# Moving the rank-32 mixer's projections and first tiles across the border between attention and the mixer

**Trace summary.** The page is one execution under the profiler, slowest core; times in us unless marked ns, Lnnn a source line. Parts: engine busy times, 40 slices in busy tenths (PEclk is TensorE's granted clock), DMA queues, the critical chain, the costliest instruction groups (busy, mean ns, idle before and its releaser), DMA issues.

```text
span 642.1 us, 9533 instructions
## 1 busy us (share of the span) xinstructions
PE 591.2 (92%) x3238; PEld 519.6 (81%) x3239; DVE 270.3 (42%) x566; ACT 241.5 (38%) x401; POOL 126.7 (20%) x130
## 2 busy tenths in 40 slices
PE   2899998899999999999999999745999999999995
PEld 1899996599899989998998999634787887888884
DVE  5366666544422122212212111684837168456321
ACT  4688875332211111121101111504736277447121
POOL 7979840000000000000000000001421222122121
PEclk9799999999999999999999999955999999999999
DMA  7687621342201000100001030415957259470110
GB/s 274 261 277 297 236 80 55 123 153 98 66 33 50 1 1 0 51 1 0 1 1 49 4 128 0 163 58 181 324 216 262 81 161 361 135 268 29 49 43 26
DMA packets 24708, 73.79 MB, mean 115 GB/s; under 512 B 2863, under 2 KB 3391, under 8 KB 24672
## 3 DMA queue, kind: packets, MB, share of 16 engines
q1 hardware_dynamic: 21584, 65.37, 28.9%
q0 software_dynamic: 2672, 7.62, 3.5%
q10 hardware_dynamic: 416, 0.33, 0.2%
HBM read 67.02 MB, written 7.34 MB: 116 GB/s over the span
## 4 chain that ended last, share of the span: by engine, by line
PE 83%; DVE 7%; issue 4%; POOL 3%; ACT 1%; ACTq 1%; DMA 1%; DVEq 0%; POOLq 0%
PE bank L461 62%; PE bank L1214 4%; PE bank L1226 3%; PE bank L1248 3%; PE bank L1247 2%; DVE wbuf L609 2%; PE bank L935 2%; PE bank L505 2%; PE bank L524 1%; POOL bias L1463 1%; PE bank L533 1%; PE bank L908 1%; PE bank L874 1%; POOL k_parts L1456 1%; DMA xs<-mixed,take 1%
## 5 line engine op out<-in xcount | busy, mean ns | idle before, releaser
L461 PE MATMUL bank<-uT,wbuf 128*128 128x384 f32 x768 | 144.9, 337 | 1.4 <-DVE uT L694 1.4
L461 PE MATMUL bank<-wbuf,hid 128*128 128x512 f32 x576 | 145.1, 396 | 0.0
L461 PEld LDWEIGHTS bank<-uT,wbuf 128*128 128x128 f32 x768 | 136.2, 188 | 6.9 <-DVE uT L694 1.6
L729 DVE SCALAR_TENSOR_TENSOR hid<-bank,hid 128x384 fp32r<-128x384 f32 x64 | 35.7, 558 | 208.4 <-ACT hid L671 208.4
L461 PEld LDWEIGHTS bank<-wbuf,hid 128*128 128x128 f32 x576 | 106.0, 188 | 20.6 <-issue 0.8
L671 ACT ACTIVATE hid<-bank 128x384 fp32r<-128x384 f32 x64 | 31.5, 492 | 226.1 <-PE bank L461 226.1
L461 PE MATMUL bank<-wbuf,xT 128*128 128x512 f32 x360 | 90.9, 403 | 1.7 <-DVE xT L1024 1.7
L461 PE MATMUL bank<-wbuf,hT 128*128 128x512 f32 x360 | 89.8, 398 | 2.4 <-DVE hT L1042 2.2
L461 PEld LDWEIGHTS bank<-wbuf,xT 128*128 128x128 f32 x360 | 68.3, 193 | 15.9 <-issue 2.1
L461 PEld LDWEIGHTS bank<-wbuf,hT 128*128 128x128 f32 x360 | 65.3, 188 | 16.3 <-issue 2.2
L1066 POOL IOTA rev<- 128x96 f32 x1 | 0.3, 294 | 315.8 <-PE bank L461 315.8
(11 more groups left out here) (174 smaller groups left out, 632.8 us busy)
## 6 DMA issues: line engine op xcount, KB each, us to landing
raw<-in_w_dram SPq DMA_DIRECT2D x32, 512.0 KB, 4.6
late_raw<-in_w_dram SPq DMA_DIRECT2D x32, 512.0 KB, 4.7
raw<-in_w_ch_dram SPq DMA_DIRECT2D x16, 512.0 KB, 3.3
k_raw<-in_kT_dram SPq DMA_DIRECT2D x7, 960.0 KB, 4.9
vs<-in_vw_dram SPq DMA_DIRECT2D x8, 715.0 KB, 4.6
q_raw<-in_qT_dram SPq DMA_DIRECT2D x7, 768.0 KB, 7.3
mixed<-x SPq DMA_DIRECT2D x12, 256.0 KB, 2.1
k_raw<-in_kT_dram SPq DMA_DIRECT2D x1, 640.0 KB, 5.1
```

The costliest lines, as they stand in the source:

```text
L461: last = pe.matmul(dst, lhs[a], rhs[b_], start=start and i == 0, stop=stop and i == 2)
L729: dve.scalar_tensor_tensor(hid[i % 2][:, 1, :], bank[3 + i % 2][:, 0:BN], 0.0, hid[i % 2][:, 0, :].bitcast(F32), ALU.max, ALU.subtract).th ...
```

**Timings so far.**

| | us |
|---|---|
| median of 3 runs | 643.66 (642.03 to 645.25) |
| the profiled execution | 643.74 |
| span of its trace | 642.1 |
| TensorE matmul busy | 591.2 (92%) |
| VectorE / ScalarE / GpSimd busy | 270.3 (42%) / 241.5 (38%) / 126.7 (20%) |
| mean granted TensorE clock | 0.966 |
| chain that ended last | TensorE 83%, VectorE 7%, issue 4%, GpSimd 3% |
| ScalarE's high half of a hidden slice, mean of 64 | 0.492 |
| VectorE's low half of a hidden slice, mean of 64 | 0.558 |

**Computes.**

```python
def _attn_ref(q, k, v, n_global, n_local):
    scores = scale * np.matmul(q, k.transpose(0, 1, 3, 2)) + bias   # bias: slope of the head times distance
    scores = np.where(keep, scores, -1000000000.0)                  # 8 global keys and 96 local ones
    a = softmax(scores)
    return np.matmul(a, v)

def _moe_ref(x, U, V, w_ch1, w_ch2):
    xt = x.transpose(0, 2, 1)
    h = xt @ U @ V                       # U: 768 x 32, V: 32 x 768
    u = x + h.transpose(0, 2, 1)
    ch = np.maximum(u @ w_ch1, 0.0) @ w_ch2
    return u + ch
...
    # then _moe2_ref: each token through the expert that its gate picks, or the expert of the token before
```

**Change tried.**

1. The scores of both heads of a group go to one PSUM bank (columns 0 to 255 and 256 to 511) where they had a bank each; two groups still alternate. Banks 2 and 3 are then free during attention.
2. The projection of the first batch is issued one tile per group in groups 30 to 35, the mixing of tiles 0, 1 and 2 in groups 39, 41 and 43, and their transposes in groups 42 and 45, all inside the attention loop, with their ScalarE and VectorE parts in the same loop.
3. The projection of the second batch is issued one tile per step in steps 8 to 13 of the first block. TensorE waits for `attn_done` in step 3 of that block.
4. V's low part is made by GpSimd between the splits of the last two pairs, as is, at its end, the low half of the first weight unit. Weight units alternate (w_ch1, w_ch2); unit 0 is split inside attention, units 1 and 2 right behind it, and unit 3 + f in step f; before, units 0 to 3 were split while the projections ran, unit 4 behind them. `q_parts` moves further back in memory, which leaves room for unit 0's low half.

The diff, cut to its core:

```diff
     WEIGH_LAG = 3
+    MIX_AT = GROUPS - TB - 3
     SCALE = 1.0 / float(D) ** 0.5
...
         k_raw = [None, sb("k_raw1", [P, 2, SK], F32, early)]
         sb("early_rest", [P, UNITS // 2 * UNIT - 2 * (S + SK)], F32, early)
+        sb("early_lows", [P, UNITS // 2, UNIT], F32, early)
...
 
-        score_bank, turn_bank, out_bank = bank[0:4], bank[4:6], bank[6:8]
+        score_bank, turn_bank, out_bank = bank[0:2], bank[4:6], bank[6:8]
...
 
-        ENTRIES = [(0, i) for i in range(RAW)]
-        for i in range(RAW):
-            ENTRIES += [(1, i), (0, RAW + i)]
-        ENTRIES += [(1, i) for i in range(RAW, UNITS)]
+        ENTRIES = [(which, i) for i in range(UNITS) for which in range(2)]
...
 
+        def h1_bank(b):
+            return bank[2 if b == 0 else 7]
+
         def mix_bank(j):
-            return bank[j] if j < BLK else bank[5]
+            return bank[3 if j < BLK else 5]
 
         def turned_bank(j):
-            return tail_bank[j] if j < BLK else bank[6]
+            return (bank[2], bank[3], bank[2])[j] if j < BLK else bank[6]
 
...
 
+        def project(pe, b, t):
+            if t == 0:
+                pe.wait_ge(const_in, 32)
+            last = pe.matmul(h1_bank(b)[0:3 * R, :], u_sb[:, t, :, :].rearrange("p a r -> p (a r)"), x[:, b * TB + t, :],
+                             start=t == 0, stop=t == TB - 1)
+            if t == TB - 1:
+                last.then_inc(h1_done, 1)
+
+        def mix(pe, j):
+            b, t = divmod(j, TB)
+            if j == 0:
+                pe.wait_ge(v_lo, 1)
+            if t == 0:
+                pe.wait_ge(h1_lo, b + 1)
+            late_enough(pe, u_done, j)
+            pe.matmul(mix_bank(j)[:, :], v_parts[:, t * P:(t + 1) * P], h1_parts[:, b, :],
+                      start=True, stop=True).then_inc(ht_done, 1)
+
+        def turn(pe, j, event):
+            if event >= BLK:
+                pe.wait_ge(ut_act, event)
+                pe.wait_ge(ut_dve, sum(u_event(i) < event for i in range(NT)))
+            elif j == BLK - 1:
+                pe.wait_ge(ut_dve, 1)
+            to = turned_bank(j) if event < BLK else bank[6]
+            for c in range(DC):
+                last = pe.transpose(to[:, c * P:(c + 1) * P], x[:, j, c * P:(c + 1) * P], ident[:, :])
+            last.then_inc(ut_done, 1)
+
+        def turn_u(pe, j):
+            pe.wait_ge(u_done, BLK if j == 1 else j + 1)
+            turn(pe, j, u_event(j))
+
...
-                          start=True, stop=True).then_inc(ht_done, 1)
-
-            def turn(j, event):
-                if event >= BLK:
-                    pe.wait_ge(ut_act, event)
-                    pe.wait_ge(ut_dve, sum(u_event(i) < event for i in range(NT)))
...
@@ -546,11 +555,7 @@
                                   [w[:, f * DM:(f + 1) * DM] for w in (hi_of[1], lo_of[1])], f == 0, f == NF - 1)
                 last.then_inc(down_step, 1)
 
-            for j in range(BLK):
-                mix(j)
-            for j in range(BLK):
-                pe.wait_ge(u_done, j + 1)
...
                         pe.wait_ge(u2_done, j + 1)
-                        turn(j, u2_event(j))
+                        turn(pe, j, u2_event(j))
                     if (j := is_logit(kb, f)) is not None:
                         logit(j)
+                    if kb == 0 and f == HALF:
+                        pe.wait_ge(attn_done, 1)
                     if (j := is_mix(kb, f)) is not None:
-                        mix(j)
+                        mix(pe, j)
                     if (j := is_turn(kb, f)) is not None:
-                        pe.wait_ge(u_done, j + 1)
-                        turn(j, u_event(j))
+                        turn_u(pe, j)
                     if f:
                         down(kb, f - 1)
                     elif kb:
...
 
-            if f < 2 * RAW:
-                return [RAW + 1 + f]
-            return [2 * RAW + (f + 1) // 2] if f % 2 and f < NF - 1 else []
+            return [3 + f] if 3 + f < 2 * UNITS else []
+
+        def keep_v_hi(act):
+            act.wait_ge(const_in, 32)
+            act.copy(v_parts[:, :], v_raw[:, :]).then_inc(v_hi, 1)
+
+        def keep_v_lo(pool):
+            band = slice(R, 2 * R)
+            pool.wait_ge(v_hi, 1)
+            pool.tensor_tensor(v_parts[band, :], v_raw[band, :], v_parts[band, :].bitcast(F32), ALU.subtract).then_inc(v_lo, 1)
+            pool.wait_ge(v_lo, 1)
+
+        def keep_h1_hi(act, b):
+            act.wait_ge(h1_done, b + 1)
+            act.copy(h1_parts[:, b, :], h1_bank(b)[0:3 * R, :]).then_inc(h1_hi, 1)
+
+        def keep_h1_lo(dve, b):
+            band = slice(2 * R, 3 * R)
+            dve.wait_ge(h1_hi, b + 1)
+            dve.tensor_tensor(h1_parts[band, b, :], h1_bank(b)[band, :], h1_parts[band, b, :].bitcast(F32),
+                              ALU.subtract).then_inc(h1_lo, 1)
+
+        def keep_u_hi(act, j):
+            act.wait_ge(ut_done, u_event(j) + 1)
+            lt = j % BLK
+            act.copy(uT[j // BLK % 2][:, 0, :, lt * P:(lt + 1) * P],
+                     turned_bank(j)[:, :].rearrange("p (c t) -> p c t", c=DC)).then_inc(ut_act, 1)
+
+        def keep_u_lo(dve, j):
+            dve.wait_ge(ut_act, u_event(j) + 1)
+            lt = j % BLK
+            to = uT[j // BLK % 2]
+            dve.tensor_tensor(to[:, 1, :, lt * P:(lt + 1) * P], turned_bank(j)[:, :].rearrange("p (c t) -> p c t", c=DC),
+                              to[:, 0, :, lt * P:(lt + 1) * P].bitcast(F32), ALU.subtract).then_inc(ut_dve, 1)
+
...
             def keep_u2(j, event):
...
-            act.wait_ge(const_in, 32)
-            act.copy(v_parts[:, :], v_raw[:, :]).then_inc(v_hi, 1)
-            for k in range(RAW):
-                entry_hi(act, k)
-            for b in range(B):
-                act.wait_ge(h1_done, b + 1)
-                act.copy(h1_parts[:, b, :], bank[5 + b][0:3 * R, :]).then_inc(h1_hi, 1)
-            for j in range(BLK):
-                keep_u(j, u_event(j))
-            entry_hi(act, RAW)
+            entry_hi(act, 1)
+            entry_hi(act, 2)
             for kb in range(NB):
                 for f in range(NF):
...
                             entry_hi(act, k)
+                        if f == NF - 1:
+                            keep_h1_hi(act, 1)
                     if (j := is_u2(kb, f)) is not None:
                         keep_u2(j, u2_event(j))
                     if (j := is_turn(kb, f)) is not None:
-                        keep_u(j, u_event(j))
+                        keep_u_hi(act, j)
             act.wait_ge(up_done, NB * NF)
             first_expert_hi(act, 0, RAW)
...
-            for j in range(BLK):
-                mix(j)
-            for j in range(BLK):
-                keep_u(j, u_event(j))
-            entry_lo(dve, RAW)
+            dve.wait_ge(lo_split, 1)
+            entry_lo(dve, 1)
+            entry_lo(dve, 2)
             for kb in range(NB):
                 for f in range(NF):
...
                     for a in range(2):
-                        last = pe.matmul(score_bank[2 * (g % 2) + h][:, 0:WIN], q_parts[:, par, h, t * P:(t + 1) * P],
+                        last = pe.matmul(score_bank[g % 2][:, h * WIN:(h + 1) * WIN], q_parts[:, par, h, t * P:(t + 1) * P],
                                          k_parts[:, par, a, h, start:start + WIN], start=a == 0, stop=a == 1)
                 last.then_inc(qk_done, 1)
...
                         weigh(g - WEIGH_LAG)
+                    if g == MIX_AT - 9:
+                        pe.wait_ge(normed, PAIRS)
+                    if 0 <= g - (MIX_AT - 9) < TB:
+                        project(pe, 0, g - (MIX_AT - 9))
+                    if g in (MIX_AT, MIX_AT + 2, MIX_AT + 4):
+                        mix(pe, (g - MIX_AT) // 2)
+                    if g == MIX_AT + 3:
+                        turn_u(pe, 0)
+                    if g == MIX_AT + 6:
+                        turn_u(pe, 1)
+                        turn_u(pe, 2)
             with pe.Else():
...
                             split_q(g // TB + 1)
+                        if g == MIX_AT - 13:
+                            keep_v_hi(act)
+                        if g == MIX_AT - 2:
+                            keep_h1_hi(act, 0)
+                        if g == MIX_AT + 1:
+                            entry_hi(act, 0)
+                        if g == MIX_AT + 4:
+                            keep_u_hi(act, 0)
+                        if g == MIX_AT + 7:
+                            keep_u_hi(act, 1)
+                        if g == MIX_AT + 8:
+                            keep_u_hi(act, 2)
             with act.Else():
                 full_act(act)
...
                         dve.wait_ge(bias_ready, head - 1)
-                    dve.tensor_tensor_reduce(TS[g % 3][:, h, 0:w], score_bank[2 * (g % 2) + h][:, 0:w],
+                    dve.tensor_tensor_reduce(TS[g % 3][:, h, 0:w], score_bank[g % 2][:, h * WIN:h * WIN + w],
...
```

(73 more changed lines are left out.)

**Effect.** New time over old: 0.9918, so faster.

The changed kernel takes 638.15 us (median of 6 runs, 636.33 to 639.45) against 642.95 us of the kernel before in the same runs (641.96 to 645.25). The ratio is 0.9918, 95% interval 0.9895 to 0.9941, so it is 5.3 us faster (3.8 to 6.8); the two medians differ by 4.8. The profiled execution took 639.32 us with a span of 637.6, against 643.74 and 642.1.

The account below looks back on a forecast made before the run. TensorE was taken to set the time: 18.25 us of border less 7.3 and 5.3 us of moved work saves 5.6, less 0.9 us of new waits and delays, net 4.7, giving 638.9 us, range 636.3 to 642.8.

Parts of the forecast that it names:

- Moved work costs its full time in both places: Attention and first block: TensorE is full, so attention takes on 7.3 us and the first block 5.3 us.
- The removed waits are the gain: Border between attention and first block: 18.25 us go, less 7.3 and 5.3 of work; 5.6 us saved, all TensorE waits.
- New waits of 0.9 us: First down product 0 to 0.5 us, first mixing product up to 0.8 for h1's low part; 0.9 us taken for all.
- The slack of the loop: Attention loop: ScalarE, 13% idle, gets about 4 us more copies, which the loop was expected to absorb.
- The shared bank changes nothing: Attention scores: sharing one bank changes no wait, since two groups alternated before as well.
- GpSimd and ScalarE holding up attention by some 9 us: Last two pairs: both engines fall behind, delaying scores and transposes; time about 648 us; chance of slower 0.07.
- hidden work: Experiments' rival, moved projections: the gain is the work itself, hidden in a stage with room; 5.3 us each, no chance given.

**Why the prediction was right.**

The main cause of the 5.3 us (0.9918, interval 0.9895 to 0.9941; 4.5 us between the two profiled spans) is that TensorE no longer stands still between attention and the mixer. Before, it took 18.25 us from the last attention product to the first block's first up product, and TensorE stood still for 4.9 us of that: 1.8 us for the last normalisation, 1.4 for h1's low part, 0.3 for the first sum, 1.4 for the last uT tile. The rest, 10.55 us of projection, 0.97 of mixing and 1.85 of transposes, was TensorE's own work and changed its place. Afterwards the up products follow the last attention product without a gap, and 1.5 us of new waits stand elsewhere. So 3.4 of the 4.5 us are idle time; about 1.2 are TensorE's work, a little shorter in its new place. With the first batch's chain put back at the border, 4.4 us of waits came back and the whole gain was gone.

- **Moved work costs its full time in both places: right.** The prediction charged 5.3 us for each batch's projection, wherever it stands, since TensorE is busy for all of the time in the middle of attention. The trace shows 0.89 us for a tile inside attention and 0.86 inside the block, against 0.88 at the border. With the first projection issued twice the kernel took 644.6 us, 6.2 above the changed one, of which 5.3 are the six added products. Only about 0.06 us comes back at each inserted product, in the scores behind it. With the first batch's work put back at the border and the second projection left in the block, the kernel took 643.15 us against 643.48 of the kernel before: hiding a projection alone gains nothing.
- **The removed waits are the gain: right in the main.** The forecast set 18.25 us of border against 7.3 and 5.3 us of work taken on and called the 5.6 us left over all waits. Waits were 4.9 of them; the other 0.8 is that mixing and turning took 2.82 us at the border and were charged 2.04. In the loop they took 2.2, a mixing product 0.29 to 0.32 and not 0.24. Attention grew by 8.25 us, the blocks by 5.48, which gives 4.52 us; 4.7 were forecast.
- **New waits of 0.9 us: too small, and in the wrong place.** The forecast had 0 to 0.5 us at the first down product (measured 0.4) and up to 0.8 at the first mixing product (none was recorded). Instead the last two weighings waited 0.5 and 0.6 us, because ScalarE's copies of the new uT tiles stand before the copies and exponentials of the last probabilities, and VectorE's low half and a division by the sums before its last copy. With the first batch's work and these copies back at the border both waits were gone. The new waits are 1.5 us, 0.6 more than forecast. That the sum came out within 0.2 us all the same is luck: the scores' 0.6 us, which the forecast did not have, made up for it. The slack of the loop took in ScalarE's added work until the loop's last groups, where nothing else is left for TensorE to do meanwhile.
- **The shared bank changes nothing: right.** With both heads' scores in one PSUM bank and nothing else changed the kernel took 643.5 us, ratio 1.0009 (0.9996 to 1.0022).
- **GpSimd and ScalarE holding up attention by some 9 us: did not happen.** The groups that take in the projection are longer for TensorE, so VectorE and ScalarE have less to do per time (ScalarE 15.28 us in a stretch of 20, instead of 17.44); no wait of TensorE on GpSimd was recorded from 40 to 200 us, and on ScalarE only the 0.5 us above.
- **What the prediction left out: the clock.** With the second projection between attention and the block, the time was 640.9 us instead of the 639 to 639.5 expected, and in its profile the granted clock fell to 0.50 over that projection, which took 8.31 us instead of 5.3. The profiles of the kernel before and of the changed one have the same fall near the start and none at the border, so the measured difference between them needs no part of it. Whether it falls there in some executions of either was not seen; one profile of each was taken.

**What to carry to other kernels.**

When one engine is full on both sides of a stage border, count its idle time at the border and not the work there: here that idle time, less the new waits, was 3.4 us of the 4.5 gained, with 13.4 us of work moved. Issue the dependent chain of the next stage early, a link at a time, between independent pieces of the stage before, and leave the last groups of the loop free of additional copies on the helper engines (that last point follows from the two waits of 1.1 us and was not tried). An experiment that moves work back without the waits, and one that does the work twice, tell hidden work from removed waits at once.

**What the runs showed that was not expected.**

The granted clock fell near the start in all six profiles (and again, to 0.50, in the routing from 420 to 440 us, behind the stages that changed), and the clock lost near the start was 3.4 us in two of them and 1.7 us in four. The kernel before and the one with only the shared bank show it plainly: with 1.7 us less lost, everything behind came 1.7 us earlier. Executions of the kernel before lie in two groups, 12 of the 31 at 641.9 to 642.5 us and 19 at 643.2 to 645.3, which would fit such a step; with one profile of it this is not shown. At the border the clock fell in three of the six: with the second projection there (3.4 us lost), with the first batch's work there (1.7) and with the first projection issued twice (1.7). It did not fall in the kernel before and with only the shared bank, which stood still there for longest (4.9 us each, against 2.4, 4.4 and 1.1 in those three). A difference of 2 us between single profiles has to be checked against these rows before it is put down to the code.

GpSimd took 2.38 us for the low half of a weight unit that VectorE makes in 1.22. It cost nothing here, since it ran while TensorE was still in attention.
